# Soft-capped attention feeding a SoLU MLP: the first MLP tile spread over the first batch, max, inverse root and transposes moved

## The diff under test

- Tile 0's input product is done chunk by chunk in slots 8, 12, 16, 20, 24 and 27, both halves each. GpSimd rounds and splits x for it, one chunk at a time (slots 6, 10, ..., 26), where ScalarE rounded the whole tile and GpSimd split it.
- Rounds 1 and 2 start at slots 29 and 41 and last 12 and 11 slots (there were three rounds of 8 from slot 28); from slot 52 on the lengths stay as they were. The weights of the output product are split a little earlier.
- VectorE takes the maximum of h ahead of the slot's sum, where it came behind it. GpSimd's inverse root moves from the round's fifth slot to two slots after the maximum. GpSimd's second q and k rounding of a pair comes a slot later.
- VectorE clears 2 of 6 buffers' spare rows ahead of the cap's constants, 4 behind them; ScalarE waits per slot for a cleared buffer, not for all.
- In the tail the transposes of a tile stand one product or half product ahead of its output product, with a second pair of buffers for the transposed tile; VectorE takes the next tile's maximum before it splits the transposed one.

```diff
...
-ROUND = [28, 36, 44, 52, 58, 64, 70, 76, 83, 90, GROUPS]
+ROUND = [None, 29, 41, 52, 58, 64, 70, 76, 83, 90, GROUPS]
+IN_TILE_0 = [8, 12, 16, 20, 24, 27]
...
+H_SLOT = [IN_TILE_0[-1]] + [ROUND[t] + IN_ENDS[ROUND[t + 1] - ROUND[t]] for t in range(1, TAIL)]
-WOUT_SLOT = [17, 21, 25, 28, 30, 32, 34, 36]
+WOUT_SLOT = [13, 17, 21, 25, 28, 30, 32, 34]
+FIRST_BATCH = NQ * PLAIN + NQ
...
+        def lnt_of(t, g):
+            if t > TAIL and t % 2:
+                return tuple(w[g][:, :, :].rearrange("p e s -> p (e s)")[:, 0:4 * TT].rearrange("p (c n) -> p c n", n=TT)
+                             for w in (q_mix, k_lo))
+            return tuple(w[:, 4 * g:4 * g + 4, :] for w in (lnt_hi, lnt_lo))
...
+            def split_x0(c, slot):
+                hi, lo = (a[:, c, :] for a in x_halves(0))
+                if splits_before(slot) > 0:
+                    pool.wait_ge(qk_split, splits_before(slot))
+                pool.wait_ge(x_ready, c + 1)
+                pool.tensor_scalar(hi, x_tile(0)[:, c, :], 1.0, 1.0, ALU.mult, ALU.mult).then_inc(x0_rounded, 1)
+                pool.wait_ge(x0_rounded, c + 1)
+                pool.tensor_tensor(lo, x_tile(0)[:, c, :], f32(hi), ALU.subtract).then_inc(x0_split, 1)
...
             for slot in range(GROUPS):
-                t, s, _ = round_of(slot)
-                if t is not None and s == 4:
-                    inverse_root(t, slot)
-                if slot + 1 in ROUND[0:TAIL]:
+                if slot + 1 in ROUND[1:TAIL]:
                     split_x(ROUND.index(slot + 1), slot)
+                if slot - 2 in H_SLOT:
+                    inverse_root(H_SLOT.index(slot - 2), slot)
...
-                    if slot == split_slot(m) + 1:
-                        round_qk(m, 1)
-                    if slot == split_slot(m) + 2:
-                        split_k(m, 1)
+                    if slot == split_slot(n) + 2:
+                        round_qk(n, 1)
+                        split_k(n, 1)
...
-            for j in range(PROBS):
+            for j in range(2):
                 dve.memset(p[j][96:128, :, :], 0.0).then_inc(rows_zeroed, 1)
...
+            for j in range(2, PROBS):
+                dve.memset(p[j][96:128, :, :], 0.0).then_inc(rows_zeroed, 1)
...
+                if slot in H_SLOT:
+                    max_h(H_SLOT.index(slot))
                 sum_tile(slot)
                 if g == 3:
                     sum_pair(n)
-                if t is not None and s == 3:
-                    max_h(t)
...
             for slot in range(GROUPS):
                 n, g = slot // NQ, slot % NQ
                 scores(slot)
...
+                if slot in IN_TILE_0:
+                    c = IN_TILE_0.index(slot)
+                    mlp_in(0, 0, (c,))
+                    mlp_in(0, 1, (c,))
...
-            mlp_in(TAIL, 0, all_in)
-            mlp_in(TAIL, 1, all_in)
-            for t in range(TAIL, TILES):
-                if t + 1 < TILES:
-                    mlp_in(t + 1, 0, all_in)
-                    mlp_in(t + 1, 1, all_in)
-                transpose_ln(t)
-                mlp_out(t, 0, all_out)
-                mlp_out(t, 1, all_out)
+            for t in range(TAIL, TAIL + 2):
+                mlp_in(t, 0, all_in)
+                mlp_in(t, 1, all_in)
+            mlp_in(TAIL + 2, 0, all_in)
+            transpose_ln(TAIL)
+            mlp_in(TAIL + 2, 1, all_in)
+            mlp_out(TAIL, 0, all_out)
+            mlp_out(TAIL, 1, all_out)
+            transpose_ln(TAIL + 1)
+            mlp_in(TAIL + 3, 0, all_in)
+            mlp_in(TAIL + 3, 1, all_in)
+            mlp_out(TAIL + 1, 0, all_out)
+            transpose_ln(TAIL + 2)
+            mlp_out(TAIL + 1, 1, all_out)
+            mlp_out(TAIL + 2, 0, all_out)
+            transpose_ln(TAIL + 3)
+            mlp_out(TAIL + 2, 1, all_out)
+            mlp_out(TAIL + 3, 0, all_out)
+            mlp_out(TAIL + 3, 1, all_out)
```

More of the change, by code:

```diff
@@ L61, in round_of @@
 def round_of(slot):
-    for t in range(TAIL):
+    for t in range(1, TAIL):
         if ROUND[t] <= slot < ROUND[t + 1]:
@@ L148, in build @@
         wout_split = sem("wout_split")
+        x0_rounded = sem("x0_rounded")
+        x0_split = sem("x0_split")
         x_rounded = sem("x_rounded")
@@ L182, in plain @@
             return tuple(x_ring[:, 2 * (n % 3) + i, S:RING] for i in range(2))
+        def lnt_of(t, g):
[3 more added lines that the diff above has]
+            return tuple(w[:, 4 * g:4 * g + 4, :] for w in (lnt_hi, lnt_lo))
         def score_bank(group):
-            return s_ps[group % 2 if group < ROUND[0] else 0]
+            return s_ps[group % 2 if group < FIRST_BATCH else 0]
         def h_of(t):
@@ L259, in _ @@
                 t, s, length = round_of(slot)
-                if t is not None and t > 0 and s == OUT_0_ENDS[length] + 1:
+                if t is not None and s == OUT_0_ENDS[length] + 1:
                     store(t - 1, 0)
@@ L330, in split_x @@
                 pool.wait_ge(qk_split, splits_before(slot))
-                pool.wait_ge(x_rounded, t + 1)
+                pool.wait_ge(x_rounded, t)
                 pool.tensor_tensor(lo, x_tile(t), f32(hi), ALU.subtract).then_inc(x_split, 1)
+            def split_x0(c, slot):
[6 more added lines that the diff above has]
+                pool.tensor_tensor(lo, x_tile(0)[:, c, :], f32(hi), ALU.subtract).then_inc(x0_split, 1)
             def inverse_root(t, slot):
@@ L349, in _ @@
             for slot in range(GROUPS):
-                t, s, _ = round_of(slot)
-                if t is not None and s == 4:
-                    inverse_root(t, slot)
-                if slot + 1 in ROUND[0:TAIL]:
+                if slot + 1 in ROUND[1:TAIL]:
                     split_x(ROUND.index(slot + 1), slot)
+                if slot - 2 in H_SLOT:
+                    inverse_root(H_SLOT.index(slot - 2), slot)
                 if slot in WIN_SLOT:
                     round_win(WIN_SLOT.index(slot), slot)
-                if slot in WOUT_SLOT and slot < ROUND[0]:
+                if slot in WOUT_SLOT and slot < FIRST_BATCH:
                     round_wout(WOUT_SLOT.index(slot), slot)
[L359 to L363, removed]
-                    if slot == split_slot(m) + 1:
-                        round_qk(m, 1)
-                    if slot == split_slot(m) + 2:
-                        split_k(m, 1)
-                        split_q(m, 1)
-            for t in range(TAIL, TILES):
[L370 to L373, removed]
+                for c in range(DC):
+                    if slot == NQ * c + 6:
+                        split_x0(c, slot)
+                for n in range(PLAIN, PAIRS):
+                    if slot == split_slot(n):
+                        round_qk(n, 0)
+                        split_k(n, 0)
+                        split_q(n, 0)
+                    if slot == split_slot(n) + 2:
+                        round_qk(n, 1)
+                        split_k(n, 1)
+                        split_q(n, 1)
+            split_x(TAIL, GROUPS)
+            split_x(TAIL + 1, GROUPS)
+            split_x(TAIL + 2, GROUPS)
+            inverse_root(TAIL, GROUPS)
+            split_x(TAIL + 3, GROUPS)
+            for t in range(TAIL + 1, TILES):
+                inverse_root(t, GROUPS)
         @block.scalar
@@ L413, in round_lnt @@
                 act.wait_ge(lnt_ready, 2 * t + g + 1)
-                if t > 0:
+                if t > TAIL + 1:
+                    act.wait_ge(out_ready, 2 * (t - 2) + 2)
+                elif 0 < t <= TAIL:
                     act.wait_ge(out_ready, 2 * t)
-                act.copy(lnt_hi[:, 4 * g:4 * g + 4, :],
+                act.copy(lnt_of(t, g)[0],
                          s_ps[1][:, g, :].rearrange("p (c n) -> p c n", n=TT)).then_inc(lnt_rounded, 1)
@@ L428, in _ @@
             act.activation(st[:, 31:32], minus_half[:, :], ACT.Tanh)
-            act.wait_ge(cap_step, 6)
-            act.activation(cap_sb[:, 6:7], cap_sb[:, 5:6], ACT.Exp).then_inc(cap_exp, 1)
-            act.wait_ge(rows_zeroed, PROBS)
+            act.wait_ge(cap_step, 3)
             for slot in range(GROUPS):
                 t, s, length = round_of(slot)
+                if slot < PROBS:
+                    act.wait_ge(rows_zeroed, slot + 1)
                 tanh(slot)
@@ L436, in _ @@
                     copy_out(t - 2, 1)
+                if slot == 0:
+                    act.wait_ge(cap_step, 6)
                 exp(slot)
-                if t is not None and s == 3:
-                    exp_h(t)
-                if slot in WOUT_SLOT and slot >= ROUND[0]:
+                if slot == 0:
+                    act.activation(cap_sb[:, 6:7], cap_sb[:, 5:6], ACT.Exp).then_inc(cap_exp, 1)
+                if slot in H_SLOT:
+                    exp_h(H_SLOT.index(slot))
+                if slot in WOUT_SLOT and slot >= FIRST_BATCH:
                     round_wout(WOUT_SLOT.index(slot))
-                if slot + 2 in ROUND[0:TAIL]:
+                if slot + 2 in ROUND[1:TAIL]:
```

(98 more changed lines are left out.)

10 lines of the change are left out of this document (4 added, 6 removed), and 9 rows, old and new, of tables (IN_0, IN_1, OUT_0, OUT_1).

## The computation

```python
# q, k, v: 4 x 12 x 448 x 64, f32
scores = scale * np.matmul(q, k.transpose(0, 1, 3, 2))
scores = cap * np.tanh(scores / cap)
attn = np.exp(scores - max); attn = attn / (sum + 1e-09)
x = np.matmul(attn, v)            # -> 1792 tokens x 768
h = x @ w_in                      # 768 x 1024
solu = h * softmax(h)
ln = (solu - mean) / np.sqrt(var + 1e-06) * g_ln
return ln @ w_out                 # 1024 x 768
```

## Baseline

| quantity | value |
|---|---|
| median of 3 runs | 485.13 us (483.92 to 485.45) |
| the profiled execution's own time | 481.99 us |
| its span | 479.9 us |
| mean granted TensorE clock | 0.979 of full speed |
| TensorE busy (matmul) | 434.7 us, 91% |
| VectorE busy | 277.6 us, 58% |
| ScalarE busy | 260.6 us, 54% |
| GpSimd busy | 174.5 us, 36% |

### One profiled run, no edit

One profiled execution on the slowest core, in us unless ns is written; L12 is line 12 of the kernel. 1 busy time (PEld: TensorE's weight loads), 2 busy tenths in 40 slices (PEclk: granted clock), 3 DMA queues, 4 the chain that ended last, 5 costly groups with the idle time before them and its releaser, 6 DMA issues.

```text
span 479.9 us, 5960 instructions
## 1 busy us (share of the span) xinstructions
PE 434.7 (91%) x2152; PEld 321.0 (67%) x2152; DVE 277.6 (58%) x425; ACT 260.6 (54%) x298; POOL 174.5 (36%) x194
## 2 busy tenths in 40 slices
PE   5798869669899899899898998999999999899987
PEld 1233346346586587687666876668778778698886
DVE  5799974785745744744747448474575541663150
ACT  4999984674665565655446455466466621222030
POOL 2176553293283292280622806328261003110000
PEclk9999979879899999999999999999999999999999
DMA  7854712253033043032230322303310000000001
GB/s 237 203 144 147 218 61 90 72 162 96 1 112 113 1 129 97 16 113 57 73 96 18 112 59 71 97 18 113 96 37 16 16 18 33 1 33 2 33 19 48
DMA packets 25757, 36.97 MB, mean 77 GB/s; under 512 B 4224, under 2 KB 23936, under 8 KB 25728
## 3 DMA queue, kind: packets, MB, share of 16 engines
q1 hardware_dynamic: 25728, 36.59, 25.9%
HBM read 31.07 MB, written 5.51 MB: 76 GB/s over the span
## 4 chain that ended last, share of the span: by engine, by line
PE 70%; DVE 10%; ACT 9%; issue 5%; POOL 5%; POOLq 0%; DVEq 0%; ACTq 0%
PE pv_ps L639 15%; PE h_ps L668 7%; PE h_ps L670 6%; PE h_ps L669 6%; ACT p L382 5%; PE s_ps L627 5%; PE out_ps L702 5%; PE s_ps L628 5%; PE out_ps L703 4%; PE out_ps L704 4%; PE s_ps L682 2%; ACT p L388 2%; PE s_ps L624 2%; DVE st L517 2%; POOL x_lo L332 2%
## 5 line engine op out<-in xcount | busy, mean ns | idle before, releaser
L475 DVE TRANSPOSE_TENSOR_REDUCE tile_sum<-p 128x28 f32<-128x896 f32 x96 | 105.6, 1105 | 78.6 <-ACT p L388 78.6
L382 ACT ACTIVATE p<-s_ps,cap_sb 112x896 f32<-112x896 f32 x96 | 96.3, 1003 | 79.6 <-PE s_ps L628 79.1
L388 ACT ACTIVATE p<-p,cap_sb 112x896 f32<-112x896 f32 x96 | 109.1, 1136 | 2.9
L337 POOL TENSOR_TENSOR st<-st,minus_half 128x1 f32<-128x1 f32 x14 | 7.8, 554 | 222.9 <-DVE st L537 222.9
L639 PE MATMUL pv_ps<-p,v 112*64 112x448 f32 x384 | 79.8, 559 | 0.2 <-issue 0.2
L702 PE MATMUL out_ps<-wout_hi,lnt_lo 128*128 128x384 f32 x192 | 66.9, 349 | 5.1 <-DVE lnt_lo L549 4.2
L627 PE MATMUL s_ps<-q_mix,k_lo 128*112 128x448 f32 x144 | 55.3, 384 | 17.1 <-ACT p L382 13.1
L668 PE MATMUL h_ps<-win_hi,x_lo 128*128 128x512 f32 x144 | 60.9, 423 | 7.7 <-issue 4.6
L703 PE MATMUL out_ps<-wout_lo,lnt_hi 128*128 128x384 f32 x192 | 64.9, 338 | 0.0
L704 PE MATMUL out_ps<-wout_hi,lnt_hi 128*128 128x384 f32 x192 | 64.8, 338 | 0.0
L670 PE MATMUL h_ps<-win_hi,x_hi 128*128 128x512 f32 x144 | 57.7, 400 | 0.0
(11 more groups left out here) (76 smaller groups left out, 588.4 us busy)
## 6 DMA issues: line engine op xcount, KB each, us to landing
q_raw<-qT SPq DMA_DIRECT2D x72, 112.0 KB, 2.8
k_raw<-kT SPq DMA_DIRECT2D x72, 112.0 KB, 2.7
v<-vP SPq DMA_DIRECT2D x48, 112.0 KB, 2.3
out<-out_rows SPq DMA_DIRECT2D x28, 192.0 KB, 1.9
solu<-w_in SPq DMA_DIRECT2D x6, 512.0 KB, 3.7
out_rows<-w_out SPq DMA_DIRECT2D x8, 384.0 KB, 3.3
x_ring<-qT SPq DMA_DIRECT2D x6, 224.0 KB, 3.4
x_ring<-kT SPq DMA_DIRECT2D x6, 224.0 KB, 4.4
```

The source lines that it names most:

```text
L382: act.activation(p[group % PROBS][0:QT, :, :], score_bank(group)[0:QT, :, 0:S], ACT.Tanh, scale=cap_sb[0:QT, 3:4]).then_inc(tanh_done, 1)
L388: act.activation(rows, rows, ACT.Exp, bias=cap_sb[0:QT, 4:5], scale=cap_sb[0:QT, 1:2]).then_inc(exp_done, 1)
L475: dve.tensor_reduce(tile_sum[:, g, :], p[group % PROBS][:, :, :].rearrange("p e (b j) -> p (e b) j", j=32), AX.X, ALU.add, apply_transpose ...
```

## A guess before measuring

TensorE was taken to bound the kernel after the first batch, with ScalarE busy nearly throughout that batch. The sum was 485.1 - 2 (start) - 11 (middle) - 4 (tail) = 468 us, range 461 to 476.

## Timing with the edit

Change in run time: -5.3%.

The changed kernel took 458.86 us (median of 4 runs, 457.96 to 460.62) against 484.52 us before (4 runs, 483.88 to 485.45): a ratio of 0.9473, 95% interval 0.9436 to 0.9511, or 25.7 us less. The profiled executions took 458.13 us (span 456.3) and 481.99 us (span 479.9). The profiled run of before is 2.5 us faster than its median, so the spans differ by 23.6 us only.

What follows compares the result with a forecast made beforehand.

Steps and rivals of the forecast that it cites:

- The start: Before the first scores: with two clears ahead instead of six, ScalarE's first tanh starts near 5.3 us, not 7.63; about 2 us.
- The order of maximum and inverse root: VectorE and GpSimd: GpSimd stops blocking on the variance, but rstd comes behind a pair's splits; counted as nothing.
- The middle: First batch and next rounds: tile 0's 36 matmuls move earlier; 7 us idle and 6 us slow clock recovered, 2 paid; net 11.
- The tail: Last tiles: other matmuls cover four split waits, 4.2 us, and one layer norm wait, 1.1 us; about 4 us gained.
- the 1 us taken off: Tail: perhaps 1 us comes back, as the last tile's norm starts only after the transposes before it.
- The strongest way to a slower kernel: First batch pays all 36 matmuls, late root holds VectorE, ScalarE's pace keeps rounds' gaps; about 490 us; chance of slower 0.02.

## Review

### Why the prediction was wrong

The direction was right, the size was not: 468 us forecast, range 461 to 476, 458.86 us measured. Stages are named by slots below: 96 slots of attention (112 keys of a pair of heads each), the first batch in slots 0 to 23, the four last MLP tiles, the tail, behind slot 95. Stage times are from one profile of each kernel.

The main cause of the measured outcome is the order of instructions on VectorE and GpSimd: the maximum of h ahead of the slot's sum, and the inverse root behind the splits, a slot later. Put alone into the kernel before, together with the second rounding of q and k a slot later and with the layer norm statistics ahead of the pair's inverse on VectorE, this took 469.61 us against 485.38 (ratio 0.9692, interval 0.9647 to 0.9738), 14.9 us of the 25.7; by the stages of its profile 7.4 us in slots 28 to 52 and 5.7 in slots 52 to 95. Taking either of the two main parts out of the changed kernel cost 7 us: 467.95 us with the maximum behind the sum, 467.65 us with the inverse root early, part of which may be the slow clock at the start of those runs (below).

Point by point:

- The start, forecast at 2 us: the first tanh came at 5.96 us instead of 7.63, 1.7 us, as forecast. How much of it lasts is open, as no run had the new start alone: slot 8 began at 22.7 us in the changed kernel's profile and at 24.2 us before, but at 23.4 to 25.2 us in the four profiles of the kernels that have the same start and one other part put back.
- The order of maximum and inverse root, forecast at nothing: this is the step that failed. The argument weighed GpSimd being free sooner against a later root, and never followed the waits across engines. Its fear, that the root would come late behind a pair's splits, shows as four waits of VectorE for the root in the rounds, of 1.0 to 2.4 us, and no gap of TensorE goes back to them. Before, the maximum stood behind a sum of 1.1 us and at times the pair's sum of 0.35 us; ScalarE's exp of h waited 2.69 us for it, the next tanh stood behind that exp, and TensorE waited 1.34 us for the tanh. The inverse root waited 14.90 us for the variance with the splits of q, k and x behind it, and TensorE then waited 0.78 and 1.16 us. From slot 52 on, where the schedule is untouched, these waits made up most of the 7.7 us of gaps; 2.7 us were left, and the stretch went from 206.1 to 200.4 us.
- The middle, forecast as 11 us from the new schedule (7 us of idle time, 6 us of slow clock, less 2 us paid in the first batch): slots 0 to 52 did get 10.0 us shorter (16.6 + 44.7 + 107.3 before, 16.8 + 56.1 + 85.7 after), but not for that reason. The schedule alone took 484.35 us against 485.38, ratio 0.9991 (0.9965 to 1.0016). Its price was mis-sized: slots 8 to 28 took 56.1 us instead of 44.7, 11.4 us against the 2 that were forecast, since each of the six chunks of tile 0 waited 1.3 to 2.1 us for its x, so that the gaps there grew from 4.0 to 7.7 us instead of shrinking, and then cost its six matmuls in full. On the other side the sum left out that the same 36 matmuls, 8.2 us at a step of 0.227 us, no longer stand behind slot 28. The two errors nearly cancelled, so it is luck that 11 us forecast stand beside 10.0 measured. The gaps and the slow clock of slots 28 to 52 that the sum gave to the schedule needed the order: with the order alone the gaps fell from 12.5 to 7.6 us and the granted clock rose from 0.91 to 0.94, with the schedule alone the gaps fell to 9.1 us and the clock was 0.89, with both they were 4.8 us and 0.98. On top of the new order the schedule is worth at most about 3 us.
- The tail, forecast at 4 us: 6.2 us in the profiles (97.6 to 91.4), and 6.3 us when the tail alone was put back (465.41 us, ratio 0.9604). All 5.3 us of waits (four for the split of the transposed tile, one for the layer norm) went, with a wait of 0.5 us for x as the only one left, and the first matmul behind each wait no longer pays for a restart: those of 384 columns stepped by 0.25 to 0.26 us behind these waits, the others by 0.175. The mechanism was right; the 1 us taken off was not.
- The strongest way to a slower kernel, about 490 us, was that the first batch pays for all 36 matmuls, the late root holds up VectorE once a round, and ScalarE's pace keeps the gaps of the rounds. The first came true. The second did four times, without a gap of TensorE. The third didn't: slots 52 to 95 kept one gap, of 2.71 us, which goes back to the statistics that now stand ahead of x on VectorE.

The parts add up only roughly. Order 14.9, tail 6.3, schedule 1 to 3 us (461.75 us with the schedule put back, against 458.86) and at most 1.7 us for the start give 22 to 26 of the 25.7 us. Each undoing was priced by ratios whose intervals are 4 to 6 us wide. Part of the 7 us each for maximum and root is the clock, which varies from run to run: in their profiles slots 0 to 8, which neither edit touches, took 1.6 and 2.2 us more than in the changed kernel. How much of the 7 us is each one's own, and what the second rounding of q and k a slot later and the place of the statistics are worth, stays open.

### What to carry to other kernels

A wait of an engine that is far from busy matters if another engine's next piece of work stands behind it in its queue. So for every cross-engine wait in the loop, look at what is queued behind the waiting instruction, and put a short instruction that others need ahead of a long one that nobody needs soon. When work is moved into earlier slots to fill gaps, check by the rows when its input is ready there: a gap of 1 us in TensorE does not take in six matmuls, and here a longer gap took its place. A change with several parts is priced stage by stage, and a stage whose schedule it leaves alone (here slots 52 to 95) shows what its quiet parts do.

### What the runs showed of the hardware

The granted clock fell after gaps of TensorE, and a gap then costs more than its length. In the kernel before it fell in or shortly behind gaps of 4.6, 4.2, 2.7 and 2.1 us, and its clock in slots 28 to 52 was 0.91; in the changed kernel it fell at gaps of 3.4 and 2.7 us. But a second gap of 2.1 us in the kernel before, and gaps of 2.1 and 2.3 us in the changed one, had no such effect. At the low level the matmuls of 512 columns stepped by 0.43 us, at the high one by 0.227 us. The Trainium skill (TensorE: Matmul & The Clock Gate, Wait — 56ns, not 53.3ns?) gives 426.7 ns for 512 columns at 1.2 GHz and 215.7 ns at 2.4 GHz; the trace agrees at the low level and is 5% longer at the high one.

The same program differed by up to 6 us from run to run with the clock: 463.91 us at a mean of 0.989, 469.99 us at 0.974 (inverse root early). In five profiles, that of the order alone and those of the four kernels with one part put back, slots 0 to 8 took 17.6 to 19.3 us instead of 16.6. In the latter four the granted clock of that stretch was 0.82 to 0.91; in the first the record shows full clock, but two matmuls by v near 17 us stepped by 0.79 and 0.74 us, twice the 0.37 us of those behind them; the changed kernel's own profile had 16.8 us at full clock. The four have the new start, as the changed kernel has, and whether the new start makes the slow clock there more likely stays open.
